# Two half-height low products of the second layer as neighbours on opposite rows

**Profile.** How to read it: one execution, slowest core, us unless ns; L and a number is a source line. 1 busy time by engine, 2 the same in 40 slices (tenths; PEclk the granted TensorE clock), 3 DMA queues, 4 the chain that set the end, 5 groups by cost and what they waited for, 6 DMA issues and landing times.

```text
span 848.7 us, 16472 instructions
## 1 busy us (share of the span) xinstructions
PE 772.6 (91%) x5728; PEld 727.8 (86%) x5728; DVE 633.7 (75%) x1839; ACT 288.6 (34%) x522; POOL 150.4 (18%) x201
## 2 busy tenths in 40 slices
PE   0999999742699999999999999999999999999996
PEld 0999999631699989998998899999989999999995
DVE  7699999888878887797788778877877883364321
ACT  4334344321333432252234224322522352243322
POOL 6565556301000110011011001100110010011001
PEclk9999999855799999999999999999999999999998
DMA  3777668403301400230032005002300230130000
GB/s 110 232 225 206 201 213 239 142 0 99 107 24 46 138 24 2 70 92 23 0 94 81 8 0 159 24 0 66 93 24 0 69 98 30 55 92 24 1 1 24
DMA packets 51696, 66.63 MB, mean 79 GB/s; under 512 B 6448, under 2 KB 42304, under 8 KB 51648
## 3 DMA queue, kind: packets, MB, share of 16 engines
q1 hardware_dynamic: 37424, 50.31, 19.8%
q10 hardware_dynamic: 11856, 7.87, 3.1%
q0 software_dynamic: 2368, 7.88, 2.9%
HBM read 57.88 MB, written 8.16 MB: 78 GB/s over the span
## 4 chain that ended last, share of the span: by engine, by line
PE 52%; DVE 17%; DMA 4%; issue 3%; ACT 2%; SPq 1%; POOL 1%; DVEq 0%; POOLq 0%; ACTq 0%
PE acc L901 19%; PE psB L901 16%; PE psA L901 15%; DMA w_raw<-in_w_dram 4%; DVE w_lo L1398 2%; DVE ab L1479 2%; DVE w_lo L1394 1%; DVE cmp L1223 1%; DVE ab_lo L1485 1%; DVE at_slot L1374 1%; DVE w_hi L1396 1%; PE psT L1008 1%; ACT a_sb L1197 1%; DVE x_lo L1424 1%; PE psT L1022 1%
## 5 line engine op out<-in xcount | busy, mean ns | idle before, releaser
L901 PE MATMUL psA<-x_hi,wa 128*128 128x384 f32 x480 | 133.9, 341 | 0.0
L901 PE MATMUL psB<-x_hi,wb 128*128 128x384 f32 x480 | 131.3, 337 | 0.0
L1479 DVE TENSOR_TENSOR ab<-a_sb,psB 128x384 f32<-128x384 f32 x96 | 53.0, 552 | 71.1 <-ACT a_sb L1197 64.3
L1197 ACT COPY a_sb<-psA 128x384 f32<-128x384 f32 x96 | 46.1, 480 | 172.1 <-PE psB L901 172.1
L869 POOL DMA_INDIRECT xg<-xs_dram,idx_g x24 | 26.3, 1097 | 438.5 <-DVE idx_g L1388 433.6
L901 PE MATMUL psB<-x_lo,wb 128*128 128x384 f32 x288 | 98.7, 343 | 0.0
L901 PE MATMUL psA<-x_lo,wa 128*128 128x384 f32 x288 | 97.3, 338 | 0.0
L901 PEld LDWEIGHTS psB<-x_hi,wb 128*128 128x128 f32 x480 | 87.4, 188 | 0.0
L901 PE MATMUL acc<-wo_hi,ab_hi 128*128 128x320 f32 x276 | 87.3, 316 | 0.0
L901 PE MATMUL acc<-wo_lo,ab_hi 128*128 128x320 f32 x276 | 86.7, 314 | 0.0
L901 PE MATMUL acc<-wo_hi,ab_lo 128*128 128x320 f32 x276 | 85.6, 310 | 0.0
(11 more groups left out here) (277 smaller groups left out, 1771.8 us busy)
## 6 DMA issues: line engine op xcount, KB each, us to landing
w_raw<-in_w_dram SPq DMA_DIRECT2D x32, 320.0 KB, 3.8
w_raw<-in_w_dram SPq DMA_DIRECT2D x32, 256.0 KB, 3.1
toks<-in_tok_dram SPq DMA_DIRECT2D x24, 324.0 KB, 3.4
qks<-in_qk_dram SPq DMA_DIRECT2D x48, 160.0 KB
w_raw<-in_w_dram SPq DMA_DIRECT2D x64, 64.0 KB, 3.2
gate<-in_tok_dram SPq DMA_DIRECT2D x6, 640.0 KB, 4.9
xs_dram<-y ACTq DMA_DIRECT2D x24, 160.0 KB, 3.5
qst<-in_qk_dram ACTq DMA_DIRECT2D x48, 60.0 KB
```

The source lines that it names most:

```text
L901: last = pe.matmul(ps, w, x, start=start, stop=stop)
L1197: act.copy(a_sb[g % 2][:, :], psA[g % 2][:, 0:CAP]).then_inc(sm["a_copied"], 1)
L1479: dve.tensor_tensor(ab[g % 2][:, :], a_sb[g % 2][:, :], psB[g % 2][:, 0:CAP], ALU.mult).then_inc(sm["ab_done"], 1)
```

**Starting point.**

- time, median of 3: 847.12 us (846.85 to 848.1)
- profiled execution: 850.41 us, span 848.7 us
- PE (TensorE matmul) busy: 772.6 us, 91%
- PEld (weight loads) busy: 727.8 us, 86%
- DVE (VectorE) busy: 633.7 us, 75%
- ACT (ScalarE) busy: 288.6 us, 34%

**Reference program.**

```python
x = moe(attention(...))       # (3072, 320); every expert takes 384 tokens
a = x @ w_a                   # 320 -> 1536
b = x @ w_b                   # 320 -> 1536
out = (a * b) @ w_out         # 1536 -> 320
```

**Modification.** For the slice of 64, the product with `x2_lo` is now made over 64 rows only: rows 0-63 for a, rows 64-127 for b. The two stand next to each other, after the two full-height products with `x2_hi`. So that b's high weights lie in rows 64-127, the halves of `wb`'s third slice are swapped: `low_rest` subtracts in rows 64-127 for a (i = 0), and in rows 0-63 for b (i = 1). The number of matmuls stays 16 in each `pair`. Left out of the sum is w_lo x_lo of this slice, which the full height had given besides.

```diff
--- before.py
+++ after.py
@@ -957,7 +957,8 @@
                               for ps, w in both for lo in range(2)], here)
                 pe.wait_ge(sm["x2_ready"], 3 * k + i + 1)
                 behind = 2 if j == 2 else 4
-                last = products([(ps, w[:, j, c], x2_lo[:, j, :], False, j == 1) for ps, w in both],
+                here_of = [slice(z * HALF, (z + 1) * HALF) if j == 2 else slice(0, P) for z in range(2)]
+                last = products([(ps, w[rows, j, c], x2_lo[rows, j, :], False, j == 1) for (ps, w), rows in zip(both, here_of)],
                                 {n - behind: x for n, x in here.items()})
             last.then_inc(sm["ab_mm"], 1)
 
@@ -967,7 +968,9 @@
             both = ((psA[g % 2][:, 0:CAP], wa), (psB[g % 2][:, 0:CAP], wb))
             steps = [(ps, w[:, j + 3 * lo, c], x[:, j, :], (j, lo) == (0, 0) and x is x2_hi, False)
                      for ps, w in both for j in range(2) for lo, x in ((0, x2_hi), (1, x2_hi), (0, x2_lo))]
-            steps += [(ps, w[:, 2, c], x[:, 2, :], False, x is x2_lo) for ps, w in both for x in (x2_hi, x2_lo)]
+            steps += [(ps, w[:, 2, c], x2_hi[:, 2, :], False, False) for ps, w in both]
+            steps += [(ps, w[z * HALF:(z + 1) * HALF, 2, c], x2_lo[z * HALF:(z + 1) * HALF, 2, :], False, True)
+                      for z, (ps, w) in enumerate(both)]
             products(steps, at).then_inc(sm["ab_mm"], 1)
 
         def project(k, g, at={}):
@@ -1415,7 +1418,8 @@
         def low_rest(i, z):
             cols_ = slice(z * F2 // 2, (z + 1) * F2 // 2)
             dve.wait_ge(sm["wab_hi"], i + 1)
-            dve.tensor_tensor(second[i][64:P, 2, cols_], wab_raw[64:P, i, 2, cols_], f32(second[i][64:P, 2, cols_]), ALU.subtract
+            rows_ = slice((1 - i) * HALF, (2 - i) * HALF)
+            dve.tensor_tensor(second[i][rows_, 2, cols_], wab_raw[rows_, i, 2, cols_], f32(second[i][rows_, 2, cols_]), ALU.subtract
                               ).then_inc(sm["wab_lo"], 1)
 
         def low(k, t, ps=psT):
```

**After the run.** The kernel now needs 1.7% more time.

The change made the kernel slower: 861.97 us (861.67 to 862.86) against 847.51 us, ratio 1.0174 with a 95% interval of 1.0159 to 1.0188, that is 14.5 us or 1.7%: less than the 2% from which a kernel counts as slower here, but clear of the noise. Forecast were 834.8 us.

The account below looks back on a forecast made before the run. The prediction took TensorE's matmul pitch to bound the expert stage, where the change acts: 847.1 us, less 14.4 for overlapping low products, plus 2.1 given back at turn ends, made 834.8 us, range 830.5 to 841.

Parts of the forecast that it names:

- TensorE bounds the expert stage, so its pitch counts: Expert stage: TensorE has hardly an idle moment, so time is matmuls times pitch; third-slice products start 0.17 us apart.
- The two low products run side by side, as the 40-row score matmuls of the attention stage seemed to: Expert stage: neighbouring 64-row products on opposite array halves overlap, like attention's score matmuls, taking about 0.19 us instead of 0.34.
- So each g saves 0.15 us: Expert stage: the low products' shorter time saves 0.15 us in each of 96 g, 14.4 us in all.
- The strongest case against it: Expert stage: low products still take turns at 0.17 us, switching costs some 0.03 us per g: 850 us; slower given 0.05.
- 2.1 us are given back because TensorE waits for VectorE at a turn's end: Expert stage, turn's end: the gain of the last two g in each of seven turns is lost, 2.1 us.
- The prediction's 1.1: Attention stage's score matmuls: a pair of halves costs 0.125 us, about 1.1 times one full matmul; ratio applied to low products.

**Why the prediction was wrong: the switch of height costs more than one product.**

The prediction held 834.8 us, faster by 12.3; measured were 861.97 us, slower by 14.5. The cause is the switch between 128-row and 64-row matmuls, twice in each of the 96 g (one g is 128 of the 1536 columns in one of the eight turns), at which no weights are loaded ahead. With the same order and the same swapped weights but full-height low products, the kernel took 846.98 us against 848.49 before, ratio 0.9997 (0.998 to 1.0014).

- *TensorE bounds the expert stage, so its pitch counts.* Right. The stage grew by 15.0 us with VectorE as busy as before, 449 us.
- *The two low products run side by side, as the 40-row score matmuls of the attention stage seemed to.* Right. They start within 0.01 us of each other. With both on the same 64 rows the kernel took 878.99 us, 30.5 over before and so 16.0 more than with the change, 0.167 us per g; with a further pair on opposite rows in 88 of the g it took 878.16 us, 0.173 us for each such pair, the pitch of one product. The Trainium skill, "TensorEngine Tiling (Array Packing)", section "Key Properties", says that different tiles can load and multiply in parallel, and the trace agrees.
- *So each g saves 0.15 us.* Wrong: this is the step that failed. The pair was priced at 0.19 us, by the mean distance in a long run of equal matmuls (sixteen score matmuls in a row), and the sum set down nothing for entering and leaving. The account of one g, by starts: the way in is 0.27 us instead of 0.17; the pair lasts 0.37 us up to the next matmul where one product's pitch is 0.17; the matmul behind that comes 0.25 us later instead of 0.14. These are 0.10, 0.20 and 0.11, some 0.41 us for the block against the 0.17 us of a product saved: a loss of about 0.23 us, as the stretch itself shows, 1.06 us instead of 0.83. Each of the two switches thus costs about 0.20 us.
- *What the switch is.* Between matmuls of one height the weights of the next are loaded while the present one runs: in one g after the change, the load for b's full-height product began at 612.17, its matmul at 612.34. The load of a 64-row operand behind a 128-row matmul began only with its own matmul, after 0.25 us without a load, and so did the first 128-row load behind the block, after 0.18: both ends are exposed. The same page and section of the Trainium skill say that a change of tiling mode, and not just of tile, drains TensorE; for a change of rows the trace agrees in so far as no load goes ahead across it, and the price here is the 0.41 us. The prediction did not use this rule. A change of the other side, from 128 to 64 weight columns and back, shows no such price in the kernel before: a product with 128 weight columns started there at 400.86, two with 64 from 401.03, the next with 128 at 401.38, the ordinary pitch of 0.17 us all through.
- *The strongest case against it* put the switch at some 0.03 us per g and the overlap at nothing, 850 us. It named the switch but priced it at less than a tenth of what it cost. It was the price, and not a missing overlap, that decided.
- *The price belongs to the switch and not to 64 rows.* With the two 64-row products separated by a full-height one, so that a g held two blocks, the kernel took 911.4 us in a single execution, 62.9 over before, and the full-height product between them stood 0.37 us from its neighbours too.
- *2.1 us are given back because TensorE waits for VectorE at a turn's end.* The link exists, with the sign turned round: a slower TensorE ate its own waits. 96 x 0.23 us would be 22 us, and the stage lost 15.0. Part of the difference lies in the g where the next matmul had a gap of its own: with transposes behind the block, the stretch from the first of the four products to the second matmul of `project` took 1.34 instead of 1.18 us, only 0.16 more. Summed over all 96 blocks in the two traces, such stretches grew by 19.5 us. TensorE's idle time in the stage fell by 4.2 of them, from 12.2 to 8.0 us; 2.6 are waits for the low part of x (3.8 to 1.2 us). That leaves 15.3, the 15.0 measured within 0.3.

The price could be read in the trace of the kernel before, in the score matmuls themselves. They and the eight bf16 ones behind them are a block of 40-row matmuls between 128-row ones. Here too the first load begins only with its own matmul (both at 103.90), and so does the first 128-row load behind the block (both at 105.22). PEld, and PE behind the block:

```profile
103.90 0.97 PEld L421 LDWEIGHTS psS<-qks 40*128 40x128 f32 x16
104.79 0.32 PEld L412 LDWEIGHTS psE<-mrow,arow 40*128 40x128 bf16 x8
105.22 0.31 PEld L429 LDWEIGHTS psT<-identf,y 128*128 128x128 f32 x3
```

```profile
105.22 0.55 PE L429 MATMUL psT<-identf,y 128*128 128x128 f32 x3
```

Taken one by one in the same trace, the sixteen start as eight pairs, two matmuls within 0.01 us. From the first pair to the second it is 0.21 us, from each later pair to the next 0.11, as from one nearly full-height matmul to the next. So the overlap was there to be seen, and complete: a pair costs 1.0 times one matmul. The prediction's 1.1, worked out from 1.00 us over all sixteen, held 0.10 us of the price of entering, spread over eight pairs; in the change the whole price falls on one.

**What to carry to other kernels.**

Before cutting matmuls to half height for the sake of running them side by side, count the switches and not only the products: here each block cost about 0.41 us at its ends and gave back 0.17 us for each pair in it, so, as an estimate from these two numbers, a block needs three such pairs before it gains. No run here tried a block of three. A rate taken from a long run of equal instructions holds inside a run only; for a single pair, look at the distances into and out of the run, and at the idle time of the weight loads, in the trace of the kernel before.

**What was not expected of the hardware.**

When the two half-height products were set apart, the full-height matmul between them took as long, 0.37 us to the next start, as a half-height pair between full-height ones. And the kernel before had a gap of the same kind, which was overlooked: a bf16 count matmul among the fp32r ones (in the search for the next expert's tokens) also finds no weights loaded ahead. Waits of PEld in the kernel before (us in total, times, longest):

```profile
PEld psT L1008 <- issue: 8.0, 48, 0.2
```

That is 0.17 us for each of 48. Whether the change of type or something else in these matmuls is the reason was not tried.
